# Attention, one dense layer and eight experts on one core: another order for splits, copies and router rounds

### What is the reference?

```python
# attention: 4 batches, 8 heads, 576 rows, head size 64, in chunks of 64 rows
scores = scale * np.matmul(q_c, k_c.transpose(0, 1, 2, 4, 3))      # per chunk of 64
attn = np.exp(scores - scores.max(-1, keepdims=True))
attn = attn / (attn.sum(-1, keepdims=True) + 1e-09)
x = np.matmul(attn, v_c)                       # then reshaped to (2304, 512)
# dense layer: w_in 512 x 2048, w_out 2048 x 512
h = x @ w_in
x = (h - np.tanh(h)) @ w_out
# experts: w_gate 512 x 8, w1 8 x 512 x 1024, w2 8 x 1024 x 512
logits = x @ w_gate
P = np.exp(logits - logits.max())
for _ in range(8):
    P /= P.sum(1, keepdims=True) + 1e-09
    P /= P.sum(0, keepdims=True) + 1e-09
    P *= N / E
out = sum(P[:, e:e + 1] * (np.maximum(x @ w1[e], 0.0) @ w2[e]) for e in range(8))
```

### What does the change do?

Nothing is added to or taken from what is computed. The steps of the later heads (j of 2 and 3) take batches 0 and 1 of both before batches 2 and 3. The operands of pair 0 (x0_...), the two first weight quads and their mixes are made at other steps, now ahead of exp_scores on ScalarE and between shift and normalise on VectorE. In the dense layer keep_p5 stands ahead of tanh11 and keep_u2 ahead of high11; up_plain_hi and up_plain_lo of the next turn stand ahead of the last tanh and gate; the operands of pair 1 for the experts (Y1) are made and stored over turns 9 to 11, not 10 and 11. Router rounds 1 to 4 take one output each, and rounds 5 and 6 stand between the quads of the next expert. The weights of the first turn come on SyncE's queue as before, those of the other turns on GpSimd's.

```diff
@@ -24,6 +24,9 @@
     FULL = 128 * RUN
     HP = H // 2
     STEPS = HP * B
+
+    STEP = [(j, b) for j in range(HP // 2) for b in range(B)]
+    STEP += [(j, b) for part in (range(0, 2), range(2, B)) for j in range(HP // 2, HP) for b in part]
     KD = D // 128
     KF = F // 128
     TOK = 384
...
@@ -231,7 +234,7 @@
         GATE_BANK = (2, 2, 6)
         lmax_ps = ps[0:1, 7 * 512:7 * 512 + 128]
         gmax_ps = ps[:, 7 * 512 + 128:7 * 512 + 129]
-        ETOT = [ps[:, b * 512:b * 512 + E] for b in (4, 2)]
+        ETOT = [ps[:, b * 512:b * 512 + E] for b in (4, 3)]
         Z_BANK, Q_BANK, W_BANK, D_BANK = (0, 1, 2, 0), 4, 5, (3, 6, 7)
         def gate_ps(pair):
@@ -373,7 +376,8 @@
             return ap.rearrange("p (k c) -> p k c", k=2)
-        X0_ORDER = [(B11, 0), (T1, 0), (B11, 1), (T1, 1)] + [(o, kt) for kt in range(2) for o in (B21, B22, T2, T3, T4)]
+        X0_ORDER = [(B11, 0), (T1, 0), (B11, 1), (T1, 1), (B21, 0), (B22, 0), (T2, 0), (B21, 1), (T3, 0), (T4, 0),
+                    (B22, 1), (T2, 1), (T3, 1), (T4, 1)]
         X0_ADDS = [(o, kt) for o, kt in X0_ORDER if o in (T1, T2, T3, T4)]
         def x0_src(o, kt):
@@ -387,15 +391,16 @@
             return X0_ADDS.index((o, kt))
-        UP_LOADS = (6, 15)
-        MIX_AT = {9: ((0, 0),), 10: ((0, 1),), 11: ((0, 2),), 12: ((0, 3),),
-                  16: ((1, 0), (1, 1)), 17: ((1, 2),), 18: ((1, 3),)}
-        PLAIN_AT = {9: 0, 16: 1}
-        MIXED_AT = {13: 0}
-        HI_AT = {7: X0_ORDER[0:1], 8: X0_ORDER[1:2], 11: X0_ORDER[2:3], 12: X0_ORDER[3:4],
-                 15: X0_ORDER[4:6], 16: X0_ORDER[6:9]}
-
-        SET_AT = {0: (X1, 0), 1: (X1, 1), 4: (X2, 0), 5: (X2, 1), 8: (Y0, 0), 9: (Y0, 1), 10: (Y1, 0), 11: (Y1, 1)}
+
+        UP_LOADS = (4, 13)
+        MIX_AT = {6: ((0, 0),), 7: ((0, 1),), 9: ((0, 2),), 10: ((0, 3),), 15: ((1, 0),), 16: ((1, 1),)}
+        TAILS_AT = {1: (1, 0), 2: (1, 1), 5: (2, 0), 6: (2, 1), 8: (3, 0), 9: (3, 1)}
+        HI_AT = {5: ((B11, 0),), 7: ((T1, 0),), 9: ((B11, 1),), 11: ((T1, 1),), 13: ((B21, 0),), 14: ((B22, 0),),
+                 15: ((T2, 0), (B21, 1)), 16: ((T3, 0), (T4, 0), (B22, 1)), 17: ((T2, 1), (T3, 1))}
+
+
+        SET_AT = {0: (X1, 0), 1: (X1, 1), 4: (X2, 0), 5: (X2, 1), 7: (Y0, 0), 8: (Y0, 1),
+                  9: (Y1, 2), 10: (Y1, 3), 11: (Y1, 4)}
         def wait(eng, semaphore, value):
             if not isinstance(value, int) or value > 0:
...
@@ -439,13 +444,18 @@
                                  src[:, 2 * j + h, FULL:S, :].rearrange("b p d -> p b d")
                                  ).then_inc(tail_loaded[j % 2], 16)
-            def load_first_up(n):
-
-                wait(sp, up_ready, 2 * n)
-                for f, at, kt in ((n, 1, slice(0, KD)), (n + QUADS1, 0, slice(2, 4)), (n + QUADS1, 3, slice(0, 2))):
+            def load_up(u, n, of, quads):
+
+                wait(sp, up_ready, 2 * u)
+                for f, at, kt in ((n, 1, slice(0, KD)), (n + quads, 0, slice(2, 4)), (n + quads, 3, slice(0, 2))):
                     width = (kt.stop - kt.start) * 128
                     sp.dma_start(up_raw[:, at * 256:at * 256 + width].rearrange("p (k f) -> p k f", f=128),
-                                 w_in_v[:, kt, f * 128:(f + 1) * 128]).then_inc(first_loaded, 16)
+                                 of(kt, f)).then_inc(first_loaded, 16)
+
+            def load_up1(i, n):
+                load_up(quad1(i, n), n,
+                        lambda kt, f: w_in_v[:, kt, i % PARTS * F1 + f * 128:i % PARTS * F1 + (f + 1) * 128], QUADS1)
+
             def load_dn1(i, x):
@@ -483,27 +493,25 @@
                     load_k(i)
                 if i + 1 < STEPS:
                     load_q(i + 1)
-                if i % B in (1, 2) and i // B + 1 < HP:
-                    load_tails(i // B + 1, i % B - 1, (q, k)[i % B - 1])
+                if i in TAILS_AT:
+                    j, x = TAILS_AT[i]
+                    load_tails(j, x, (q, k)[x])
                 if i in UP_LOADS:
-                    load_first_up(UP_LOADS.index(i))
+                    load_up1(0, UP_LOADS.index(i))
             sp.dma_start(wg[:, :, :], w_gate.rearrange("(k p) e -> p k e", p=128)).then_inc(gate_loaded, 16)
             for x in range(2):
                 load_dn1(0, x)
             for i in range(TURNS1):
+                last = i == LAST1
                 for x in range(2, KF1):
                     load_dn1(i, x)
                 for x in range(2):
-                    if i < LAST1:
+                    if last:
+                        load_dn2(0, 0, x)
+                    else:
                         load_dn1(i + 1, x)
-                    else:
-                        load_dn2(0, 0, x)
-                if i == LAST1 - 1:
-                    for x in range(4):
-                        keep_operand(Y1, x)
-                elif i == LAST1:
-                    for x in range(4, 7):
-                        keep_operand(Y1, x)
+                for x in {LAST1 - 2: range(0, 3), LAST1 - 1: range(3, 5), LAST1: range(5, 7)}.get(i, ()):
+                    keep_operand(Y1, x)
             for order in range(PAIRS):
                 i0 = E * order
                 if order == 0:
...
@@ -632,6 +640,8 @@
                 for u, x in MIX_AT.get(i, ()):
                     MIX[x](u)
+            mix_s2(1)
+            mix_s4(1)
             for i in range(1, TURNS1):
                 for n in range(QUADS1):
                     load_up1(i, n)
...
@@ -797,10 +807,10 @@
                 keep_p1(u, 0)
                 dn_chunk_hi1(i, 0)
                 dn_chunk_hi1(i, 1)
+                keep_p5(u)
                 tanh11(i, 0)
-                keep_p5(u)
+                keep_u2(u, 0)
                 high11(i, 0)
-                keep_u2(u, 0)
             def second_quad1(i):
                 u = quad1(i, 1)
@@ -819,24 +829,20 @@
             def down1(i):
+                u0, u1 = quad1(i + 1, 0), quad1(i + 1, 1)
+                g, part = SET_AT.get(i, (None, None))
                 tanh12(i, 1)
+                up_plain_hi(u0, 0)
                 tanh22(i, 1)
                 high12(i, 1)
                 high22(i, 1)
                 dn_chunk_hi1(i, 3)
                 tanh21(i, 1)
                 high21(i, 1)
-                u0, u1 = quad1(i + 1, 0), quad1(i + 1, 1)
-                g, second = SET_AT.get(i, (None, None))
-                up_plain_hi(u0, 0)
                 up_mixed_hi(u0, 0)
-                if second == 0:
-                    set_his(g, (0, 1))
+                set_his(g, {0: (0, 1), 2: (0, 1), 3: (3,), 4: (5,)}.get(part, ()))
                 up_plain_hi(u1, 1)
-                if second == 0:
-                    set_his(g, (2, 3))
-                elif second == 1:
-                    set_his(g, (4, 5, 6))
+                set_his(g, {0: (2, 3), 1: (4, 5, 6), 2: (2,), 3: (4,), 4: (6,)}.get(part, ()))
                 up_mixed_hi(u1, 1)
@@ -901,29 +907,27 @@
             for s in range(STEPS + 2):
                 if s >= 5:
                     store_x(s - 5)
+                x0_his(HI_AT.get(s, ()))
+                if s == 8:
+                    up_plain_hi(0, 0)
+                elif s == 12:
+                    up_mixed_hi(0, 0)
                 if s >= 2:
                     exp_scores(s - 2)
                 copy_turned(s)
-                x0_his(HI_AT.get(s, ()))
-                if s in PLAIN_AT:
-                    up_plain_hi(PLAIN_AT[s], PLAIN_AT[s])
-                if s in MIXED_AT:
-                    up_mixed_hi(MIXED_AT[s], MIXED_AT[s])
-
-
-            x0_his([(B21, 1)])
+
+
+            up_plain_hi(1, 1)
             keep_p1(0, 0)
             store_x(STEPS - 3)
-            x0_his([(B22, 1)])
+            x0_his([(T4, 1)])
             keep_p5(0)
             copy_turned(STEPS + 2)
             up_mixed_hi(1, 1)
-            x0_his([(T2, 1)])
+            store_x(STEPS - 2)
             tanh11(0, 0)
-            store_x(STEPS - 2)
+            keep_u2(0, 0)
             high11(0, 0)
-            x0_his([(T3, 1), (T4, 1)])
-            keep_u2(0, 0)
             store_x(STEPS - 1)
             dn_chunk_hi1(0, 0)
             dn_chunk_hi1(0, 1)
...
@@ -1183,41 +1187,54 @@
                 rest12(i, 1)
                 rest22(i, 1)
                 dn_chunk_lo1(i, 3)
+                u0, u1 = quad1(i + 1, 0), quad1(i + 1, 1)
+                g, part = SET_AT.get(i, (None, None))
+                up_plain_lo(u0, 0)
                 gate21(i, 1)
                 rest21(i, 1)
-                u0, u1 = quad1(i + 1, 0), quad1(i + 1, 1)
-                g, second = SET_AT.get(i, (None, None))
-                up_plain_lo(u0, 0)
-                for m in range(3):
-                    y(i, 1, m)
+                y(i, 1, 0)
+                y(i, 1, 1)
                 up_mixed_lo(u0, 0)
+                y(i, 1, 2)
                 y(i, 1, 3)
                 if i == PARTS + 1:
                     copy_gate(0)
                 elif i == 2 * PARTS + 1:
```

(154 more changed lines are left out.)

### What does the profiler show before the change?

How to read it: one execution, slowest core, us unless ns; L and a number is a source line. 1 busy time by engine, 2 the same in 40 slices (tenths; PEclk the granted TensorE clock), 3 DMA queues, 4 the chain that set the end, 5 groups by cost and what they waited for, 6 DMA issues and landing times.

```text
span 2114.7 us, 31775 instructions
## 1 busy us (share of the span) xinstructions
PE 2011.4 (95%) x11251; PEld 1844.0 (87%) x11251; DVE 1241.8 (59%) x1893; ACT 852.9 (40%) x1545; POOL 684.2 (32%) x907
## 2 busy tenths in 40 slices
PE   6699999999688999999999999999999999999999
PEld 6698898899686999988899998889998889999988
DVE  5776656667655665555556555455555555555553
ACT  4554444444431444433344433334443334444332
POOL 5622323223322333333323333333333333333330
PEclk9899989989878999999999999999999999999999
DMA  9421111212331222211252221212234122222211
GB/s 202 100 65 56 60 45 55 64 47 80 125 145 50 71 70 70 79 60 59 69 193 81 70 70 64 64 60 79 70 124 149 55 66 69 69 76 73 66 53 50
DMA packets 94908, 167.80 MB, mean 79 GB/s; under 512 B 33392, under 2 KB 40048, under 8 KB 94832
## 3 DMA queue, kind: packets, MB, share of 16 engines
q1 hardware_dynamic: 70416, 99.79, 15.6%
q0 software_dynamic: 22816, 66.61, 9.7%
q10 hardware_dynamic: 1600, 0.39, 0.1%
HBM read 151.01 MB, written 15.73 MB: 79 GB/s over the span
## 4 chain that ended last, share of the span: by engine, by line
PE 74%; DVE 8%; ACT 5%; issue 4%; POOL 4%; DMA 4%; SPq 1%; POOLq 0%; ACTq 0%; DVEq 0%
PE ps L1538 13%; PE ps L1539 12%; PE ps L1540 12%; PE ps L1657 11%; PE ps L1656 11%; PE ps L1655 11%; DVE up_lo L1072 2%; DMA up_raw<-in_moe_w 2%; DMA up_raw<-in_moe_w_in 2%; PE ps L1635 1%; POOL up_raw L568 1%; ACT up_hi L719 1%; DVE up_lo L1077 1%; ACT up_hi L715 1%; POOL up_raw L601 1%
## 5 line engine op out<-in xcount | busy, mean ns | idle before, releaser
L1538 PE MATMUL ps<-set_b,up_hi 128*128 128x384 f32 x1456 | 494.6, 340 | 33.6 <-ACT kept L743 18.1
L1540 PE MATMUL ps<-set_b,up_lo 128*128 128x384 f32 x1456 | 491.4, 338 | 0.0
L1539 PE MATMUL ps<-set_b,up_hi 128*128 128x384 f32 x1456 | 491.4, 337 | 0.0
L568 POOL DMA_DIRECT2D up_raw<-in_moe_w x288 | 208.4, 728 | 472.0 <-DVE up_lo L1077 436.3
L1538 PEld LDWEIGHTS ps<-set_b,up_hi 128*128 128x128 f32 x1456 | 276.4, 190 | 42.6 <-ACT kept L743 20.1
L1539 PEld LDWEIGHTS ps<-set_b,up_hi 128*128 128x128 f32 x1456 | 276.8, 190 | 2.9
L1540 PEld LDWEIGHTS ps<-set_b,up_lo 128*128 128x128 f32 x1456 | 276.4, 190 | 0.0
L1275 DVE SCALAR_TENSOR_TENSOR acc<-ps,P,acc 128x512 f32<-128x512 f32 x126 | 94.6, 750 | 282.7 <-PE ps L1657 282.7
L715 ACT ACTIVATE up_hi<-up_raw 128x768 fp32r<-128x768 f32 x120 | 101.1, 842 | 380.3 <-DMA up_raw<-in_moe_w 319.1
L595 POOL TENSOR_TENSOR up_raw<-up_raw 128x256 f32<-128x256 f32 x120 | 90.0, 750 | 507.8 <-DVE up_lo L1072 507.7
L1657 PE MATMUL ps<-dn_hi,h_lo 128*128 128x512 f32 x576 | 226.2, 393 | 0.0
(11 more groups left out here) (133 smaller groups left out, 3468.0 us busy)
## 6 DMA issues: line engine op xcount, KB each, us to landing
dn_raw<-in_moe_w SPq DMA_DIRECT2D x192, 256.0 KB, 2.6
up_raw<-in_moe_w POOLq DMA_DIRECT2D x96, 256.0 KB, 3.1
up_raw<-in_moe_w POOLq DMA_DIRECT2D x192, 128.0 KB, 2.8
dn_raw<-in_moe_w_out SPq DMA_DIRECT2D x48, 256.0 KB, 2.8
xs<-ring SPq DMA_DIRECT2D x28, 384.0 KB, 3.5
set_b<-xs SPq DMA_DIRECT2D x12, 768.0 KB, 5.7
up_raw<-in_moe_w_in POOLq DMA_DIRECT2D x22, 256.0 KB, 3.1
up_raw<-in_moe_w_in POOLq DMA_DIRECT2D x44, 128.0 KB, 2.8
```

The lines of the kernel that those rows point to most:

```text
L568: pool.dma_start(up_raw[:, at * 256:at * 256 + width].rearrange("p (k f) -> p k f", f=128), of(kt, f)).then_inc(up_loaded, 16)
L1538: nc.tensor.matmul(dst, ah, bh, start=first and kt == 0, stop=False, skip_group_check=True)
L1539: nc.tensor.matmul(dst, ah, bl, start=False, stop=False, skip_group_check=True)
L1540: last = nc.tensor.matmul(dst, al, bh, start=False, stop=kt == 1, skip_group_check=True)
```

### What were the times without the change?

| | before |
|---|---|
| time, median of 3 (lowest to highest) | 2115.2 us (2112.88 to 2115.52) |
| profiled execution: time, span | 2116.39 us, 2114.7 us |
| PE busy | 2011.4 us, 95% |
| PEld busy | 1844.0 us, 87% |
| DVE busy | 1241.8 us, 59% |
| ACT busy | 852.9 us, 40% |
| POOL busy | 684.2 us, 32% |
| mean granted TensorE clock | 0.97 |
| chain that ended last | PE 74%, DVE 8%, ACT 5%, issue 4%, POOL 4%, DMA 4% |

### What happened to the run time?

The kernel now needs 3.7% less time.

| | before | after |
|---|---|---|
| time, median (lowest to highest), 4 runs each | 2114.04 us (2107.8 to 2115.52) | 2035.13 us (2029.47 to 2036.08) |
| ratio to before (95% interval) | | 0.9627 (0.96 to 0.9653) |
| span of the profiled execution | 2114.7 us | 2034.1 us |

What follows compares the result with a forecast made beforehand. From 700 us on TensorE is always busy in the expert loops, so only what lies ahead can move. Terms 20 + 6 + 6 + 22 + 9 + 6 = 69 us off give 2046 us, range 2022 to 2082.

Steps and rivals of the forecast that it cites:

- Copies ahead of the tanh: First layer's twelve turns: copying product 5 out before the tanh takes away 20 of TensorE's 22.6 us of waits.
- Next weights earlier: Dense turns: the weight-split chain starts ahead of a gate and an output; 6 of 7.9 us waiting for product 1 go.
- The clock: Over 110 to 620 us, dips of the granted clock after waits sum to some 45 us; half, 22, comes back.
- The ring at the layer's end: Layer's end: product 1's copy waits 13.3 us behind ring-slot stores; pair 1's operands over three turns take 6 away.
- Router rounds: Router: one round per output takes away 12 us, rounds 5 and 6 between the next expert's quads give back 3; 9 net.
- Attention: Attention's last steps wait 4.72 us behind five DVE operations; with batches 0 and 1 first these fill gaps; net 6 us.
- The way to a slower kernel that was named: Turn 9's store wait and router rounds among quads stall TensorE over 10 us each, clock stays low, attention's steps grow: 2122 us.

### Why was the prediction right, and where its terms were off?

The kernel was forecast at 2046 us, within 2022 to 2082, and took 2035.13, from 2114.04. The main cause is the dense layer. Its twelve turns, from attention's end to the last logits, went from 476.2 to 420.1 us, 56 of the 81 us between the two profiled executions. Two reorderings bring most of it: ScalarE copies a finished product out of PSUM ahead of a tanh that must wait, and the next turn's weights are split earlier. The kernel that has both, but not the spread of pair 1's operands over three turns, saves 45.7 us there in its profiled execution.

- **Copies ahead of the tanh.** The forecast was that TensorE's 22.6 us of waits for the copy of product 5 would go, since that copy's input had been ready while ScalarE waited for another one. They went to 1.3 us. Moved alone in the kernel before, the two copies took it from 2111.34 to 2079.49 us, the layer down by 29.5 us and these waits to 0.5 us. The Trainium skill, "PSUM — Partial Sum Buffer", section "Engine vs sequencer instructions", says that the queues of ScalarE, VectorE and GpSimd are strict FIFO; by that rule the trace agrees, with a 0.47 us copy begun at 339.07 behind a tanh that began at 338.64 after 2.14 us of waiting.
- **Next weights earlier.** Forecast as 6 us of waits for the copy of product 1. The mechanism was right and the size too small: this part alone in the kernel before took it to 2076.39 us, 35 off, and the layer down by 37.5. It took away those 7.9 us, 9.7 us of the waits for product 5 as well, and 21 us of busy time, with the clock no longer falling in the turns. That earlier weights also shorten the waits for product 5 was not in the forecast.
- **The clock.** Forecast: half of 45 us of dips, 22. TensorE's busy time in the layer fell from 428.7 to 407.1 us for the same matmuls, 22. The half was given without a reason, so that it fits is partly luck, and it was added as a term of its own. Outside the blocks of logits and the long wait at the end, the clock fell in seven places of the layer before, in one with the copies moved alone, and in none with the weights early alone or in the kernel after. So either part of the change brings most of this gain, 13 and 21 us of busy time, and the second adds little but its waits: with the copies put back in the kernel after it took 2054.33 us, 19 more by the medians and 23 by the ratios to before. Six of the 22 us lie in the first two blocks of logits, which took 19.1 us with a wait of 1.9 us just ahead of each and 13.0 without.
- **The ring at the layer's end.** Forecast 6 us for spreading pair 1's operands over three turns. The wait fell from 13.3 to 2.3 us; with the spread undone in the kernel after it was 11.0 us, behind a split that waited 7.46 us for a store, and the kernel took 2039.57 us, 4 us more by the medians, its interval overlapping that of the kernel after. In the profiled executions the layer differs by 10.4 us, so the size of this term stays between them.
- **Router rounds.** Forecast 9 us. This step failed. With one round per output the two waits fell from 6.90 and 2.86 us to 2.88 and 1.53, but with the rounds put back in the kernel after it took 2036.2 us, 1 us more by the medians and 3 by the ratios, no difference that could be measured. The single traces leave room for up to 5 us: from the first sum over experts to the end, four kernels with the old rounds took 1468.5 to 1475.7 us and four with the new ones 1464.5 to 1469.6. Of 5.3 us of waits spared in all, 2 come back in the next expert's quads; and the slow products after the waits were counted as saved, although the clock there was 0.80 in the kernel before and 0.88 in the one with the copies moved alone, at equal waits. What sets the clock in this stretch stays open.
- **Attention.** Forecast 6 us, measured 18: the last product of attention came at 91.0 instead of 108.9 us. This term was three times too small because it was read from one wait of 4.72 us near the end. The gain lies in all the steps: VectorE waited 14.2 us in 16 steps for an exponential and 9.3 us for high parts, and 4.4 and 1.2 us after, because most of this time now holds the work on the next stage's operands. No term was given to the clock here, although 8 of the 18 us are busy time. With that work put back behind the normalising the kernel took 2048.82 us and attention 105.4 us, so the gap is worth some 14 of the 18 us; kernels with the same attention differ by up to 4 us.

In the dense layer the four terms sum to 54 us, against 56 measured, although early weights did far more than their 6 us and part of what the two reorderings do is the same. The terms too small (attention, by 12 us) and too large (router, by 6 to 8) partly cancelled. So the total came closer than its terms. The way to a slower kernel that was named did not occur: no wait of over 3 us arose in the turns with early stores, and attention's steps got shorter.

### What carries over to other kernels?

Where an in-order engine makes several things for a faster one, put what has its input ready and a consumer waiting ahead of what must wait itself. Fill an engine's recurring short waits inside each step with the next stage's work: sixteen waits of 0.9 us, 14.2 in all, were worth more here than the one wait of 4.72 us that the eye falls on. And before adding up two remedies, ask whether they cure the same waits and the same dips of the clock: 29.5 and 37.5 us alone were 45.7 together here.

### What did the runs show of the hardware?

Short waits lowered the granted clock, but not each time. It was 0.89 over 15 us in a turn with two waits of 1.52 and 2.76 us, 4 us apart, and 1.00 behind a wait of 1.60 or of 2.60 us. In the kernel after with the copies put back, a lone wait of 2.77 us was followed by 1.00 in one turn and by 0.89 in another. No run here settles what decides. The clock also fell without any wait: 0.67 in the 15 us that hold a block of logits (matmuls with 8 columns), in a stretch in which TensorE shows as busy all the time. Such a block took 9.4 to 9.7 us where a wait of 1.9 us stood just ahead of it, and 5.3 to 7.7 us in the kernel after, without one. The two levels show in the spacing of the same 384-column matmul in the turn of the kernel before that dips: 0.17 us at 339.9 us and 0.32 us at 341.2. The Trainium skill, "TensorE: Matmul & The Clock Gate", section "What's actually happening", gives 1.2 and 2.4 GHz as the two states; the spacing agrees, with a ratio of 1.9.
